# Retention attention, a dense layer and eight routed experts on one core: first expert's rows by transposes, its first product by high parts first, one mask in the first step, keys and values by token loaded first

## The edit

Five edits. (1) `turn_first` for j = 0 and 1 uses `pe.transpose`, and for j = 2 a matmul with `is_transpose=True` whose accumulation is left open as before. (2) The three products of parts of the first product come in the order high by high, weights' low part, rows' low part, for all experts. (3) In the first expert's first group PE waits for the high part of the last 128 tokens at the start of each `t`, and for their low part only ahead of the product that reads it. (4) `add_state(3)` and `mask(4)` move from step 1 of block 0 to step 0. (5) From chunk 5 on, `kin` and `vin` are loaded ahead of `kT` and `qT`.

```diff
@@ load_chunk
-                for name in ("kT", "qT", "vin", "kin"):
+                for name in ("kT", "qT", "vin", "kin") if n <= CPB else ("kin", "vin", "kT", "qT"):
@@ turn_first
                     if j < CT - 1:
-                        last = pe.matmul(first_ps[t][:, j * P:(j + 1) * P], xg[j][:, t * P:(t + 1) * P], ident,
-                                         start=(j == 0), stop=True, skip_group_check=True)
+                        last = pe.transpose(first_ps[t][:, j * P:(j + 1) * P], xg[j][:, t * P:(t + 1) * P], ident)
                         continue
...
-                    last = pe.matmul(third_ps[t], xg[j][:, t * P:(t + 1) * P], ident, start=True, stop=False, skip_group_check=True)
+                    last = pe.matmul(third_ps[t], xg[j][:, t * P:(t + 1) * P], ident, start=True, stop=False, is_transpose=True,
+                                     skip_group_check=True)
@@ the experts' first product
                             pe.wait_ge(first_lo_done, t + 1)
-                            pe.wait_ge(third_lo_done, t + 1)
+                            pe.wait_ge(third_hi_done, t + 1)
...
-                        for n_, (w, x) in enumerate(((w1_hi, xg_hi), (w1_hi, xg_lo), (w1_lo, xg_hi))):
+                        for n_, (w, x) in enumerate(((w1_hi, xg_hi), (w1_lo, xg_hi), (w1_hi, xg_lo))):
+                            if p == 0 and f == 0 and x is xg_lo:
+                                pe.wait_ge(third_lo_done, t + 1)
@@ DVE, the steps
                     square(i)
+                    if i == 0:
+                        add_state(CPB - 1)
+                        dve.wait_ge(decay_halved, 1)
+                        mask(CPB)
                     if i:
                         g_low(i - 1)
...
                     if blk == 0 and f == FIRST_SCORE_AT:
-                        add_state(CPB - 1)
-                        dve.wait_ge(decay_halved, 1)
-                        mask(CPB)
                         add_state(CPB)
```

## What the kernel has to compute

```python
# 1: retention, 4 batches x 8 heads x 768 steps x 64
for t in range(S):
    state = gamma * state + outer(k[t], v[t])
    y[t] = scale * q[t] @ state
x = y by token                               # 3072 x 512
# 2: dense layer
h = x @ w_in; g = s * relu(h)**2 + b; x2 = g @ w_out      # 512 -> 2048 -> 512
# 3: eight experts, 384 tokens each
logits = x2 @ w_gate                         # greedy assignment by sorted logits, capacity 384
for e in range(8):
    out[mask_e] = relu(x2[mask_e] @ w1[e]) @ w2[e]        # 512 -> 1024 -> 512
```

## Baseline

| | |
|---|---|
| median of 3 runs | 936.05 us (935.75 to 936.5) |
| profiled execution, its own time | 937.1 us |
| its span in the trace | 935.3 us |
| PE busy | 924.5 us, 99% of the span |
| DVE, ACT, POOL busy | 55%, 32%, 25% |
| mean granted TensorE clock | 0.999 |

### Its profile

The page is one execution under the profiler, slowest core; times in us unless marked ns, Lnnn a source line. Parts: engine busy times, 40 slices in busy tenths (PEclk is TensorE's granted clock), DMA queues, the critical chain, the costliest instruction groups (busy, mean ns, idle before and its releaser), DMA issues.

```text
span 935.3 us, 18539 instructions
## 1 busy us (share of the span) xinstructions
PE 924.5 (99%) x7461; PEld 749.0 (80%) x7461; DVE 515.9 (55%) x1218; ACT 296.0 (32%) x557; POOL 231.1 (25%) x216
## 2 busy tenths in 40 slices
PE   8999999999999999999999999999999999999997
PEld 6777777777787777777777777778999999999996
DVE  6775566565666466467676676762534434434420
ACT  3453444343443452010101010101443534534421
POOL 5232222222222000001110111001443552643611
PEclk9999999999999999999999999999999999999999
DMA  9996757666665478667676867284635645645500
GB/s 336 314 317 228 244 215 254 224 232 228 242 232 193 180 248 320 241 208 224 212 235 196 238 200 229 85 271 144 226 114 179 202 122 172 203 135 158 180 34 34
DMA packets 81317, 192.93 MB, mean 206 GB/s; under 512 B 8880, under 2 KB 17584, under 8 KB 81232
## 3 DMA queue, kind: packets, MB, share of 16 engines
q1 hardware_dynamic: 77200, 178.98, 56.9%
q0 software_dynamic: 3840, 12.59, 4.1%
q10 hardware_dynamic: 192, 0.19, 0.1%
HBM read 128.54 MB, written 63.18 MB: 205 GB/s over the span
## 4 chain that ended last, share of the span: by engine, by line
PE 93%; DVE 3%; DMA 2%; SPq 1%; issue 0%; ACT 0%; POOLq 0%; POOL 0%; DVEq 0%
PE bank L1062 28%; PE bank L1183 28%; PE bank L1240 14%; PE bank L1225 14%; PE bank L995 3%; PE bank L905 1%; PE bank L1203 1%; PE bank L929 1%; PE bank L864 1%; PE bank L893 1%; PE bank L1096 1%; DMA staging<-in_w_in 1%; DMA early_qT<-in_q_turned 1%; PE bank L965 0%; SPq L446 0%
## 5 line engine op out<-in xcount | busy, mean ns | idle before, releaser
L1062 PE MATMUL bank<-x,wi_hi 128*128 128x512 f32 x768 | 240.7, 395 | 0.0
L1062 PEld LDWEIGHTS bank<-x,wi_hi 128*128 128x128 f32 x768 | 141.7, 188 | 44.6 <-issue 10.9
L689 POOL TENSOR_TENSOR w_lo<-w_raw,w_hi 128x512 fp32r<-128x512 f32 x72 | 93.9, 1312 | 302.0 <-ACT w_hi L803 301.8
L1062 PE MATMUL bank<-x,wi_lo 128*128 128x512 f32 x384 | 149.6, 390 | 0.0
L1183 PE MATMUL bank<-wo_b,g_back 128*128 128x512 f32 x552 | 137.6, 399 | 0.0
L1311 DVE SCALAR_TENSOR_TENSOR u_sb<-u_sb,cst 128x512 f32<-128x512 f32 x96 | 77.9, 812 | 98.5 <-ACT u_sb L733 98.5
L803 ACT ACTIVATE w_hi<-w_raw 128x512 fp32r<-128x512 f32 x128 | 76.5, 636 | 158.1 <-DMA w_raw<-in_w 157.8
L733 ACT ACTIVATE u_sb<-bank 128x512 f32<-128x512 f32 x96 | 57.4, 598 | 184.1 <-PE bank L1062 182.0
L1183 PEld LDWEIGHTS bank<-wo_b,g_back 128*128 128x128 f32 x552 | 99.7, 189 | 19.0 <-issue 0.8
L1617 DVE TENSOR_TENSOR w_lo<-w_raw,w_hi 128x512 fp32r<-128x512 f32 x56 | 62.6, 1118 | 62.4 <-ACT w_hi L803 62.3
L1612 DVE SCALAR_TENSOR_TENSOR e_lo<-bank,e_hi 128x384 fp32r<-128x384 f32 x64 | 35.5, 554 | 99.7 <-ACT e_hi L841 99.7
(11 more groups left out here) (209 smaller groups left out, 1214.5 us busy)
## 6 DMA issues: line engine op xcount, KB each, us to landing
g_rows<-g_sb SPq DMA_DIRECT2D x96, 512.0 KB, 3.0
g_back<-g_rows SPq DMA_DIRECT2D x80, 512.0 KB, 4.0
w_raw<-in_w SPq DMA_DIRECT2D x128, 256.0 KB, 3.8
x_rows<-x SPq DMA_DIRECT2D x25, 256.0 KB, 5.0
g_back<-g_rows SPq DMA_DIRECT2D x16, 384.0 KB, 4.6
kT<-in_k_turned SPq DMA_DIRECT2D x22, 256.0 KB, 4.0
qT<-in_q_turned SPq DMA_DIRECT2D x22, 256.0 KB, 3.7
vin<-in_v SPq DMA_DIRECT2D x22, 256.0 KB, 4.1
```

The costliest lines, as they stand in the source:

```text
L689: pool.tensor_tensor(low, w_raw[:, (p * E_PIECES + n) % RAW, :], high.bitcast(F32), ALU.subtract).then_inc(w1_lo_done, 1)
L1062: last = pe.matmul(up[i % 2][:, :], w[:, t, fs], x[:, half, t, :], start=(t == 0 and n_ == 0), stop=(t == DT - 1 and n_ == 2))
```

## Forecast, written ahead of the run

PE bounds the kernel, busy 924.5 of 935.3 us at top clock, so only fewer passes or shorter PE waits help. 0.43 + 0.58 + 0.90 = 1.91 us off 936.05 gives 934.1 us; 8-in-10 range 933.1 to 935.5.

## Measured

The edit hardly moved the run time (-0.19%).

The changed kernel takes 934.07 us (median of 11 runs, 933.33 to 935.29) against 936.01 us for the kernel before (11 runs, 935.5 to 936.5) beside it: 1.94 us less. The ratio is 0.9981, with a 95% interval of 0.9974 to 0.9989, or 1.0 to 2.4 us. The forecast was 934.1. The profiled execution took 935.03 us.

What follows compares the result with a forecast made beforehand.

Steps and rivals of the forecast that it cites:

- the line of what can be told: Whole kernel: a measurement tells about 0.2% from no change, 1.87 us or 934.18 us; the forecast lies on it.
- The mask: Dense layer, first step: PE no longer idles ahead of the gate's first product L965; gain 0.43 us, low bound 0.
- hidden second cause: At L965: the quarter of `w_turned` might also hold the product, landing just then; low bound of the gain 0.
- the collision on DVE and POOL: Ahead of step 4: POOL's earlier chunk 4 queries meet DVE's weight pieces; loss up to 1.3 us if cover were gone.
- Keys and values first: Dense layer, chunk 8: `kin` issued 1.84 us earlier ends PE's wait ahead of the increment; gain 0.58 us, low bound 0.
- So 0.58 us are lost: At chunk 8: the increment starts 0.87 us behind L905 instead of an undisturbed chunk's 0.29 us.
- Transposes: First expert's rows, j = 0 and 1: four transposes take 0.44 us instead of 0.89; gain 0.90 us, low bound 0.45.
- High parts first: First expert's first product: it starts 0.4 to 0.5 us earlier on top of 0.90; new order costs later experts nothing.
- Edits 2 and 3 and j = 2 are worth 0 us at the end: First expert: their earlier start becomes a longer wait for `e_lo`; up to 0.5 plus 0.2 us if DVE's piece isn't held.
- the DVE piece of 3.70 us: First expert, at 657.12: a weight piece ahead of `e_lo`, tied to the last tile's store, moves only 0.90 us earlier.
- all counts: Rival at the first expert: DVE's piece is not held, 0.65 us come on top; 2.56 us gained, 933.5 us, chance 0.15.

Runs made afterwards that it cites:

- e3_turns: Kernel before with only the first expert's rows turned by transposes, order and waits of the products unchanged: 934.92 us against 935.9, ratio 0.9991.
- e1_mask: Kernel before with only the mask of chunk 4 and one addition to the state moved to step 0: 935.6 us against 935.9, ratio 0.9998.
- e2_kin: Kernel before with only the order of a chunk's four loads changed: 935.94 us against 935.9, ratio 1.0.
- e6_blocks: Kernel before with both dense-layer edits (mask move and load order), the three expert edits left out: 935.26 us against 935.76, ratio 0.9991.
- e8_prio_after: Changed kernel, with DVE making the first expert's f = 0 weight piece behind `e_lo` of f = 1: 934.09 us against 935.76 for the kernel before.
- e7_prio_before: Kernel before, with DVE making the first expert's f = 0 weight piece behind `e_lo` of f = 1: 935.89 us against 935.76, ratio 1.0002.
- e10_late_old: Kernel before with chunk 8's four loads issued one step later, behind one more spill, in the old order: 940.93 us against 935.93, ratio 1.0058.
- e12_after: The changed kernel measured once more, nothing altered, against the kernel before on the same chip: 934.1 us against 935.93, ratio 0.9982.

## Afterwards

### Why the prediction was right, and where it was right by luck

**The total** was forecast as 1.91 us and measured as 1.94 (and 1.83 in the repeat). The direction, the size and the remark that it lies on the line of what can be told all came out. But of the three terms of the sum only the first did: they were 0.43, 0.58 and 0.90 us, and the runs show about 0.4, 0 to 0.1 and 1.4.

**The mask: right.** The wait is in all six profiles with the old place, with a mean distance of 0.75 us instead of 0.32. `w_turned` was no hidden second cause, and the collision on DVE and POOL stayed covered: in the changed kernel the two pieces did stretch, from 1.29 us to 2.37 us, and the third ended at 32.36 instead of 30.43, of which 0.75 us are the later start of the steps; PE didn't wait at step 4.

```profile
28.05 2.37 DVE L1266 TENSOR_TENSOR wi_lo<-staging,wi_hi 128x512 fp32r<-128x512 f32 x2
...
31.68 0.68 DVE L1266 TENSOR_TENSOR wi_lo<-staging,wi_hi 128x512 fp32r<-128x512 f32 x1
```

**Keys and values first: the step that failed is "So 0.58 us are lost".** They were lost in the one execution that was profiled. The step took a transfer's late landing as a property of the kernel. PE was due at the increment at 78.97 + 0.29 = 79.26, and POOL's decay ended at 79.74, 0.48 us late; in the six other profiles with the old order it ended 0.29 to 0.96 us early at that chunk. In the median the edit is worth 0 to 0.1 us (934.23 to 934.1, and 935.9 to 935.94), within the error of both. The mechanism was right: when the loads are made late, `kin` first saves 1.2 us in the traces and 3.7 us in the medians. The edit is an insurance.

**Transposes: right in kind and nearly in size.** From the first turn to ACT's copy of the last tile it was 650.73 - 645.19 = 5.54 us before and is 649.57 - 644.98 = 4.59 in the changed kernel. That is 0.95 us for j = 0 and 1 (forecast 0.90).

```profile
644.98 0.66 PE L1151 MATMUL bank<-cst,x 128*128 128x128 f32 x4
```

Of the 1.09 us of `e3_turns` the rest, 0.14, is j = 2, forecast as 0.2. The rule of the Trainium skill (TensorE: Matmul & The Clock Gate, Terms), that transpose mode is four times faster for FP32, would give as an estimate 1.34 us instead of 0.90 for the first two blocks; the trace doesn't agree, four transposes take 0.44 us and not 0.22. The Trainium skill (TensorE: Matmul & The Clock Gate, Part 4) says that a transpose doesn't count as busy for the clock in the same way as a matmul; in this case's traces, where at most twelve stand in a row for 1.31 us, the granted clock stayed at the top.

**High parts first: the start was right, its loss was not.** The first product starts 0.46 us earlier behind ACT's copy (1.81 to 1.35; forecast 0.4 to 0.5). The step that failed is "Edits 2 and 3 and j = 2 are worth 0 us at the end": it took the DVE piece of 3.70 us as one that always comes. Of the profiles in which it stands ahead of `e_lo` it was held in one, that of before. The five others with the old experts' part (`e1_mask`, `e2_kin`, `e6_blocks` and the two with delayed loads) show that piece at 0.69 to 0.72 us and no wait for `e_lo`. The rival "all counts" was right about the experts' part.

**Together**, the distances of the traces give 0.43 + 1.41 = 1.84 us and the load order 0 to 0.1, which is the measured 1.94 within its interval. Two mistakes of 0.5 us, of one origin and opposite sign, cancelled. The numbers on record gave a hint of that origin: the profiled execution was 1.05 us above the median (937.1 to 936.05), and the two events that it held come to 0.58 + 0.48 = 1.06 us. This is a fit in size and no proof, as the start-up moves by as much from one execution to the next, but it was reason to doubt both. The forecast took the profiled execution's waits off the median, in which they are mostly not contained.

### What to carry to other kernels

Before a wait of half a microsecond goes into a sum, ask whether it would be there in another execution: if what ends it is a transfer that lands half a microsecond late, or an instruction of unusual length, it is an event; if it is an engine's own list in a fixed order, as with the mask, it stays. A profiled execution that is slower than the median by as much as the waits found in it is a sign of events. An edit against such an event brings little in the median, and may still be worth having for the case in which the loads come late. Compare distances between two landmarks inside each trace, and over several kernels' traces, rather than absolute times of two traces; the entry into the loop alone moved by 0.75 us.

### What the runs showed of the hardware

**The held DVE piece had started a few tenths of a microsecond later against POOL than the others.** POOL in the kernel before, its third gather and the first low parts behind it:

```profile
656.75 0.95 POOL L682 DMA_INDIRECT x<-x_rows,token_list  x1 [0.31 <-issue]
657.73 2.54 POOL L689 TENSOR_TENSOR w_lo<-w_raw,w_hi 128x512 fp32r<-128x512 f32 x2
```

and in the changed kernel:

```profile
655.59 0.94 POOL L682 DMA_INDIRECT x<-x_rows,token_list  x1 [0.30 <-issue]
656.56 2.55 POOL L689 TENSOR_TENSOR w_lo<-w_raw,w_hi 128x512 fp32r<-128x512 f32 x2
```

Before, DVE's piece started 0.37 us behind the start of that gather and took 3.70 us, until POOL's two `w_lo` were done (660.27) and half a microsecond on. After, it started 0.09 us behind the gather's start and took 0.69. In the ten other profiles in which it stands ahead of `e_lo` it started 0.00 to 0.13 us behind and took 0.69 to 0.72. In `e8_prio_after`, where it starts at 655.73 and POOL's `w_lo` at 655.81, it was held again: two pieces took 3.78 us. In `e7_prio_before` it starts at 657.21, 0.28 us behind the start of POOL's `w_lo`, and two pieces took 3.43. The Trainium skill (SBUF — State Buffer, Who interferes with whom) says that a DVE instruction with two SBUF inputs contends with a GpSimd one that reads SBUF; that whoever issues first gets the shared pair for the whole instruction, while the other fully blocks, it says of DVE's modes that use both ports. Full blocking agrees with the 3.70 us. If the first to issue wins here too, the starts in the trace don't show it: in the kernel before DVE's piece starts 0.61 us ahead of POOL's first `w_lo` and still ends behind the second. A late part of the gather may be what held it; no run here takes that apart, and it stays open.

**Transfer landings move by over a microsecond from one execution to the next.** In six of the seven profiles with the old load order POOL's decay of chunk 8's keys began between 77.04 and 78.70 us, though PE came to that chunk within 0.4 us of the same time (78.6 to 79.0). From the issue of `kin` to the decay it took 4.93 to 6.38 us there, and for chunk 7 in the seven profiles 4.09 to 6.84 us. Why a 256 KB load is sometimes 1.5 us later isn't shown.

**The start-up moves too.** In the profiled execution of the changed kernel the sixteen instructions of the first scores (L869) took nearly twice as long as in the one of before. Changed kernel first:

```profile
6.04 2.08 PE L869 MATMUL bank<-qT,kT 64*128 64x128 f32 x16 [0.23 <-DMA qT<-in_q_turned]
```
```profile
5.22 1.16 PE L869 MATMUL bank<-qT,kT 64*128 64x128 f32 x16
```

The median duration of one is 417 ns there and 272 ns before. The trace's record of the granted clock begins, at the upper level, at 9.7 us in this execution and at 4.2 us in that of before. `e10_late_old` is alike (9.8 us), and these two enter the step loop at 22.59 and 22.77 us; the twelve others, with a record from 4.2 to 6.2 us on, at 21.50 to 22.02. That PE ran at the lower level until then fits the durations, but no row gives the clock of that stretch. The edits don't make this part of the spread: `e12_after`, the same kernel, enters at 21.50 us.
